# Attention numerators on four column tiles, and fewer waits for weights on TensorE

## The diff under test

The numerators of each head are computed in two halves of the head dimension, 32 columns each, so that numerators stand on four column tiles, the same four as the denominators. Rows and columns of the result in `ps_num` stay as they were. In the feed-forward part a product waits for the weights only if it is P1 or P7, the first of its part.

```diff
+QROWS = P // 4
...
             def numerators(c):
...
+                tiles = [(h, half) for h in range(2) for half in range(2)]
                 for sign in range(2):
-                    for h in range(2):
-                        pe.matmul(ps_num[h * HEAD_DIM:(h + 1) * HEAD_DIM, 0:HALF], kv[:, sign, h, 0:HEAD_DIM],
+                    for i, (h, half) in enumerate(tiles):
+                        pe.matmul(ps_num[i * QROWS:(i + 1) * QROWS, 0:HALF],
+                                  kv[:, sign, h, half * QROWS:(half + 1) * QROWS],
                                   eq[:, sign, h, c * HALF:(c + 1) * HALF], start=(sign == 0), stop=(sign == 1),
                                   skip_group_check=True)
                 for sign in range(2):
-                    for h in range(2):
-                        for half in range(2):
-                            at = c * HALF + half * QUART
-                            rows = (2 * h + half) * (P // 4)
-                            last = pe.matmul(ps_num[rows:rows + P // 4, HALF:HALF + QUART],
-                                             kv[:, sign, h, HEAD_DIM:VW].broadcast_to([P, P // 4]),
-                                             eq[:, sign, h, at:at + QUART], start=False, stop=(sign == 1),
-                                             skip_group_check=True)
+                    for i, (h, half) in enumerate(tiles):
+                        at = c * HALF + half * QUART
+                        last = pe.matmul(ps_num[i * QROWS:(i + 1) * QROWS, HALF:HALF + QUART],
+                                         kv[:, sign, h, HEAD_DIM:VW].broadcast_to([P, QROWS]),
+                                         eq[:, sign, h, at:at + QUART], start=False, stop=(sign == 1),
+                                         skip_group_check=True)
                 return last
...
             def product(u, i):
                 s, j = divmod(u, UNITS)
-                pe.wait_ge(ff.wc_lo, 2 * u + (1 if i < P7 else 2))
+
+                if i in (P1, P7):
+                    pe.wait_ge(ff.wc_lo, 2 * u + (1 if i == P1 else 2))
                 if j == 0:
                     pe.wait_ge(ff.xc_lo, COMBOS * s + i + 1)
```

More of the change, by code:

```diff
@@ L245, in store_den @@
     sp.wait_ge(ff.num_copied, 2 * n + c + 1)
-    sp.dma_start(d_dram[c], ff.num[s][0:P:P // 4, c, HALF:HALF + QUART]).then_inc(ff.den_stored, 16)
+    sp.dma_start(d_dram[c], ff.num[s][0:P:QROWS, c, HALF:HALF + QUART]).then_inc(ff.den_stored, 16)
 def load_den(sp, ff, n, d_dram):
```

## What the kernel has to compute

```python
def phi(x):
    proj = np.einsum('bhsd,df->bhsf', x, w_phi)
    proj = proj - np.max(np.abs(proj), axis=-1, keepdims=True)
    return np.concatenate([np.exp(proj), np.exp(-proj)], axis=-1)
q_p, k_p = phi(q), phi(k)                     # batch 4, heads 8, seq 576, head_dim 64, features 2 x 128
kv = np.einsum('bhsf,bhsd->bhfd', k_p, v)
z = np.sum(k_p, axis=2)
num = np.einsum('bhsf,bhfd->bhsd', q_p, kv)
den = np.einsum('bhsf,bhf->bhs', q_p, z)[..., None] + 1e-06
x = num / den                                 # then reshaped to 2304 tokens x 512
h = ((x @ w1) * (x @ w2)) @ w3                # w1, w2: 512 x 1024, w3: 1024 x 1024
x = h @ w_out                                 # 1024 x 512
y = np.maximum(x @ w_in, 0.0) ** 2            # 512 x 2048
out = y @ w_out2                              # 2048 x 512
```

## Baseline

| what | value |
| --- | --- |
| time, median of 3 runs | 921.61 us (919.05 to 921.98) |
| the profiled execution's own time | 919.4 us |
| its span | 917.6 us |
| TensorE matmul busy over the span | 896.3 us (98%), 5776 instructions |
| TensorE weight loads busy | 797.3 us (87%) |
| TensorE matmul busy, 0 to 340 us (attention part) | 323.41 us |
| TensorE matmul busy, 340 to 917 us (feed-forward part) | 572.87 us of 577 |
| VectorE, ScalarE, GpSimd busy | 582.9, 409.6, 218.5 us |
| granted TensorE clock, 0 to 340 and 340 to 917 us | 0.99 and 1.00 of full speed |

### Its profile

One profiled execution on the slowest core, in us unless ns is written; L12 is line 12 of the kernel. 1 busy time (PEld: TensorE's weight loads), 2 busy tenths in 40 slices (PEclk: granted clock), 3 DMA queues, 4 the chain that ended last, 5 costly groups with the idle time before them and its releaser, 6 DMA issues.

```text
span 917.6 us, 15307 instructions
## 1 busy us (share of the span) xinstructions
PE 896.3 (98%) x5776; PEld 797.3 (87%) x5776; DVE 582.9 (64%) x732; ACT 409.6 (45%) x675; POOL 218.5 (24%) x222
## 2 busy tenths in 40 slices
PE   6899999999999999999999999999999999999998
PEld 6778788787788999999999998889888999889897
DVE  3555655456376667576766688777777677766652
ACT  3645444444433345344534463544544444634333
POOL 0000000000545324332443225322152312113100
PEclk9999999999999999999999999999999999999999
DMA  6544434344341113311231133221223212132201
GB/s 184 156 115 146 135 109 148 122 131 145 115 141 46 48 46 106 124 48 46 95 135 46 67 118 134 73 93 46 104 104 119 89 46 92 46 134 74 69 24 70
DMA packets 62023, 89.19 MB, mean 97 GB/s; under 512 B 29840, under 2 KB 40464, under 8 KB 61200
## 3 DMA queue, kind: packets, MB, share of 16 engines
q1 hardware_dynamic: 61968, 88.45, 29.2%
HBM read 74.13 MB, written 14.30 MB: 96 GB/s over the span
## 4 chain that ended last, share of the span: by engine, by line
PE 59%; DVE 1%; ACT 0%; issue 0%; ACTq 0%
PE banks L858 30%; PE banks L902 21%; PE banks L880 7%; DVE wc L186 0%; DVE wprod_lo L1072 0%; DVE pg L1058 0%; ACT wc L180 0%; ACT stage L978 0%; DVE c L1049 0%; ACTq L937 0%
## 5 line engine op out<-in xcount | busy, mean ns | idle before, releaser
L858 PE MATMUL banks<-xc,wc 128*128 128x384 f32 x2016 | 412.8, 340 | 5.5 <-DVE c L1049 3.0
L858 PEld LDWEIGHTS banks<-xc,wc 128*128 128x128 f32 x2016 | 361.8, 189 | 29.1 <-issue 4.9
L938 ACT COPY s<-banks 128x384 f32<-128x384 f32 x144 | 69.1, 480 | 238.3 <-PE banks L858 238.3
L155 POOL TENSOR_TENSOR w_raw<-w_raw 128x256 f32<-128x256 f32 x48 | 37.9, 789 | 445.9 <-DMA w_raw<-in_w_units 445.8
L1049 DVE TENSOR_TENSOR c<-s,banks 128x384 f32<-128x384 f32 x144 | 79.5, 552 | 97.3 <-PE banks L858 63.1
L186 DVE TENSOR_TENSOR wc<-w_raw,wc 128x1024 fp32r<-128x1024 f32 x96 | 114.3, 1199 | 22.7 <-ACT wc L180 22.7
L1058 DVE TENSOR_TENSOR pg<-c,pg 128x384 fp32r<-128x384 f32 x120 | 93.5, 785 | 43.8 <-ACT pg L945 42.8
L902 PE MATMUL banks<-wprod_hi,pg 128*128 128x512 f32 x432 | 113.0, 393 | 0.0
L902 PE MATMUL banks<-wprod_lo,pg 128*128 128x512 f32 x432 | 112.2, 393 | 0.0
L945 ACT CAST pg<-c 128x384 fp32r<-128x384 f32 x120 | 61.8, 515 | 93.5 <-DVE c L1106 54.5
L880 PE MATMUL banks<-pg,wprod_hi 128*128 128x256 f32 (+1 forms) x384 | 97.7, 338 | 1.3 <-DVE pg L1058 1.3
(11 more groups left out here) (64 smaller groups left out, 948.7 us busy)
## 6 DMA issues: line engine op xcount, KB each, us to landing
w_raw<-in_w_units SPq DMA_DIRECT2D x48, 384.0 KB, 3.8
wo_raw<-in_w_out SPq DMA_DIRECT2D x24, 512.0 KB, 3.5
w_raw<-in_w_units SPq DMA_DIRECT2D x48, 128.0 KB, 3.8
k_raw<-in_kT SPq DMA_DIRECT2D x16, 320.0 KB, 3.2
q_raw<-in_qT SPq DMA_DIRECT2D x16, 320.0 KB, 3.6
stage<-r_dram SPq DMA_DIRECT2D x32, 144.0 KB, 3.0
x_raw_dram<-stage SPq DMA_DIRECT2D x16, 288.0 KB, 3.4
x_raw<-x_raw_dram SPq DMA_DIRECT2D x3, 1536.0 KB, 6.7
```

The lines of the kernel that those rows point to most:

```text
L858: last = pe.matmul(bank, ff.wc[u % 2][:, w, i, k * P:(k + 1) * P], x[:, a, k, :], start=(i in (P1, P2, P5) and t == 0 and k == 0), stop=(t ...
L938: act.copy(out[:, :], y_bank).then_inc(copied, 1)
```

## Measured

The kernel now needs 0.51% less time.

| | before | after |
| --- | --- | --- |
| time, median | 921.61 us (918.05 to 928.21, 11 runs) | 916.32 us (912.14 to 918.18, 11 runs) |
| ratio to the kernel before | | 0.9949, 95% interval 0.9928 to 0.9970 |
| profiled execution: time, span | 919.4, 917.6 us | 916.32, 914.5 us |
| matmul busy | 896.3 us, 5776 instructions | 890.8 us, 6032 instructions |
| matmul busy, 0 to 340 us | 323.41 us | 320.48 us |

The kernel became faster by 0.51% (0.30 to 0.72%), or 4.7 us (2.8 to 6.6) of 921.6; the medians differ by 5.3 us. The two profiled spans differ by 3.1 us.

A forecast was written before the change was run, and what follows sets the result against it. TensorE, busy 323.4 us of the first 340 us, was taken as the limit in the attention part. From 921.6 us, 4.6 us for the numerators and 1.0 us for removed waits gave 916.0 us, range 911.5 to 921.5 us.

The forecast's parts named there:

- the price that the prediction took: Numerators to denominators in each attention call: the change of tile width costs about 0.15 us of drain, and goes away.
- its working: Numerator instruction lasts 0.406 us, rounds come every 0.26 us; about 0.41 - 0.26 = 0.15 us is drain.
- Eight more instructions a call: Numerators on four tiles: rounds keep their length, and the eight more instructions should run beside the others.
- The strongest way to a slower kernel: Tile width not the cause; eight additional loads and matmuls a call at 0.027 us each: 7 us more, 928.6 us; slower 0.08.
- The count of the calls: Attention part: 0.15 us a call, all 32 calls counted in full, 4.6 us less.
- The second term: Feed-forward part: 240 waits, nearly always satisfied, go; taken as 1 us less, from 4.9 us idle with "issue" before weight loads.

## Afterwards

### Why the prediction was right

The forecast was 916.0 us (911.5 to 921.5) and the measured time 916.32 us against 921.61: 5.3 us less by the medians, 4.7 us (2.8 to 6.6) by the ratio of all runs, 0.9949.

**The main cause is a change of tile width that TensorE no longer makes inside each call.** A call computes the numerators and denominators of 288 tokens for a pair of heads. Before, numerators used two column tiles of 64 and denominators four of 32. The denominators' first weight load waited 0.44 us, until the numerators were nearly out of the array. With both on four tiles this wait is gone, a call takes 1.60 us in place of 1.74, and a pair of heads, with two calls, 13.99 in place of 14.29. With this part of the change alone, and all waits for weights kept, the time was 0.9943 (0.9921 to 0.9966) of the kernel before, as with the full change (0.9949, 0.9928 to 0.9970).

**That it is the change of width, and not the four-wide numerators, was shown from both sides.** With numerators and denominators both two tiles wide (half of the denominators left out to keep the length) the call took 1.61 us and the time was 0.9955 (0.9927 to 0.9983) of that before. With a second change of width put into each call it took 1.89 us, and a pair 14.58. The whole time then rose by 1.5 us only (0.2 less to 3.2 more), where ten pairs alone took 2.9 us more in the profiled execution; why the total rose less is open, the length of the call is not.

**So a change costs 0.14 to 0.15 us here, the price that the prediction took; its working was right only in part.** It supposed that the array empties: a numerator instruction lasts 0.41 us, rounds come every 0.26 us, so waiting for the end costs the difference. The single starts in the traces divide the 0.15 us otherwise. Rounds behind the first follow every 0.24 us. The denominators start 0.34 us after the last round of numerators, 0.10 us later than that pace and some 0.06 us before its modelled end; the first rounds of numerators and of denominators are each shorter by 0.02 to 0.03 us in the kernel after. That the two sums agree so well is partly luck. The Trainium skill, TensorEngine Tiling (Array Packing), Key Properties, says that changing the tiling mode, and not merely the tile, drains the engine. The traces agree in the main: with one width throughout, the denominators' first weight load starts together with the last round of numerators, and with two widths only when that round is nearly out.

**Eight more instructions a call cost nothing, as forecast.** Sixteen numerator instructions took 1.18 us and eight took 1.19: a round of 288 columns takes 0.24 us whether it holds two instructions or four. The strongest way to a slower kernel, 0.027 us for each additional load and matmul, did not occur.

**The count of the calls was too generous.** The prediction took all 32 calls in full, 4.6 us (with its rounded 0.15 us it would be 4.8), on the ground that matmuls follow in nearly every place with no wait on another engine. Only 20 of them lie where that is so: between the k projections of the sixth and sixteenth pair TensorE is never idle, and these calls gave 3.05 us. Eight calls lie ahead of the sixth pair. There TensorE waits for VectorE's shifted k features before the q projections, and an earlier finish mostly lengthens that wait. In the second pair it grew from 1.20 to 1.35 us, just by what the call had saved; all of these waits summed to 7.2 us before and 8.2 after, with 0.7 us more on shifted q features, so in the profiled execution nothing was gained. With the numerators alone changed, 0.95 us was. The last four calls saved TensorE 0.60 us of work, but the gap in front of the feed-forward part grew by nearly as much, from 1.85 to 2.41 us. The first product there came 0.5 to 0.6 us after GpSimd's last sum of weights of the attention part in every trace, so it seems to wait for GpSimd and not for TensorE; no run tested this.

**The second term, 1 us for 240 removed waits, is not supported.** The steady feed-forward stretch, 70% of the span, took 638.72 us before and 639.04 after; it was 638.88 us with only the waits removed, and 639.52 us with 1008 satisfied waits added, whose time was 0.9996 (0.9977 to 1.0015) of that before. With only the waits removed the kernel did measure 0.9978 (0.9959 to 0.9998), some 2 us less, but no stretch of its trace shows a gain, and the full change was no faster than its numerators alone. This remainder stays open; it may be scatter, as the interval nearly reaches 1.

So the mechanism was right, and that the sum, 5.6 us, came so close to the measured 4.7 to 5.3 is in part luck. What can be traced to the calls is 3.05 us, and up to 1 us more ahead of the sixth pair in one execution of two; the interval, from 2.8 us on, holds 3.05 us, and what the rest is, if there is a rest, isn't shown. A further 1.05 us of the difference between the two profiled executions fell in the first feed-forward products. The first 30 of them took 7.02 us before, for more than 3 us of it at half the clock, 5.46 after at the full clock, and 8.21 with the numerators alone changed, so this is scatter between executions and no gain.

### What to carry to other kernels

When small matmuls of different column width follow each other on TensorE, look for idle time of "issue" before the first weight load of the new width. Only a part of such a gap is cost; here 0.14 to 0.15 us of the 0.44 shown. Put neighbours on the same tiles, even if that doubles the instructions, and count only the calls behind which TensorE doesn't wait for another engine: here 20 of 32. Removing satisfied waits brought nothing here that a trace shows.

### What was not expected of the hardware

- Satisfied waits were nearly free on TensorE while it had work: 1008 more of them, in 377 more semaphore instructions, came with 0.80 us in 639, at most 1 ns a wait if all of it is theirs.
- The first 16 matmuls on features took 3.67 us in six of the seven traces and 2.50 us in one, the granted clock being 1.00 in all. With the matmuls behind them and a start 0.29 us sooner, that trace was 2.85 us ahead at the second pair.
- Where the feed-forward part begins, TensorE stood idle for 1.85 to 5.18 us. In all seven traces the first product came 0.5 to 0.6 us after the end of GpSimd's last sum of weights. In the longest case the delay goes back over GpSimd and VectorE to a DMA, for whose data VectorE had waited 3.41 us.
- The 30 products behind this gap took 5.46 to 8.21 us. In six traces the granted clock was 0.50 (1.2 GHz, not 2.4) for a part of them, after 1.85 us or more without a matmul, or already in the gap. In the seventh, the kernel after, it stayed at 1.00 in spite of a gap of 2.41 us, and fell to 0.50 at 255 us, behind a second idle time of 1.80 us. Before the gap it was 1.00 in all. The two places, this one and the first pair, move the span as much as the whole change does.
